# Low parts of the next tokens made one pass ahead and kept in DRAM, and the last tokens turned between the products

### Which function is being tuned?

```python
def _moe2_ref(x, w_gate, w1, w2):          # x 3072x384, w1 8x384x1024, w2 8x1024x384
    ...                                    # P: 8 Sinkhorn rounds on exp(x @ w_gate)
    for e in range(E):
        h = np.maximum(x @ w1[e], 0.0)
        ye = h @ w2[e]
        out += P[:, e:e + 1] * ye
    return out.astype(np.float32)
```

### What was edited?

The low parts of x for the next pass are no longer made at the end of a pass. From the seventh group of a pass on, in every other group, ScalarE makes the high part of one block of the next 1024 tokens, VectorE its low part, and SyncE stores that in DRAM (`xs_dram`). At the end of the pass SyncE loads `xs_lo` from DRAM in five parts, each as soon as the products that read the old one are done. ScalarE still makes `xs_hi` at the end of the pass. The differences of x (`mix_x`) are made in the groups of expert 1 and no longer in those of the last expert.

At the end of the kernel, the outputs of the first 512 of the last 1024 tokens are emptied by ScalarE and VectorE together, and their four transposes stand between and behind the last three triples; those of the second 512 follow.

```diff
+            AHEAD_FROM = 6
+
+            def next_of(g):
+                p, i = GROUPS[g][0], g - first_of(GROUPS[g][0]) - AHEAD_FROM
+                return i // 2 if p < PAIRS - 1 and i % 2 == 0 and 0 <= i < 2 * LX else None
+
+            def next_x(p, i):
+                if i < 3:
+                    return x2T[:, i, tokens_of(p + 1, 0)]
+                return x_mix[:, i - 3] if i < 8 else x2T[:, i - 7, tokens_of(p + 1, 1)]
...
+                    def store_next(p, i):                                    # SyncE
+                        sp.wait_ge(next_lo_done, LX * p + i + 1)
+                        sp.dma_start(xs_dram[p, :, i], next_lo[:].bitcast(F32)).then_inc(next_stored, 16)
+
+                    def load_xs(p, part):
+                        a, b = X_PARTS[part]
+                        if part == 0:
+                            sp.wait_ge(next_stored, 16 * LX * p)
+                        sp.wait_ge(product_done, NM * last_of(p - 1) + X_PART_FREE[part])
+                        sp.dma_start(xs_lo[:, a:b].bitcast(F32), xs_dram[p - 1, :, a:b]).then_inc(xs_loaded[part], 16)
...
+                        if next_of(g) is not None:
+                            store_next(GROUPS[g][0], next_of(g))
+                        if g == last_of(GROUPS[g][0]) and g + 1 < NG:
+                            for part in range(len(X_PARTS)):
+                                load_xs(GROUPS[g][0] + 1, part)
...
-                        pe.wait_ge(xs_lo_done, len(X_PARTS) * p + X_PART_OF[j])
+                        if p == 0:
+                            pe.wait_ge(xs_lo_done, X_PART_OF[j])
+                        elif g == first_of(p):
+                            pe.wait_ge(xs_hi_done, len(X_PARTS) * p + X_PART_OF[j])
+                            for part in range(X_PART_OF[j]):
+                                pe.wait_ge(xs_loaded[part], 16 * p)
...
-                    for g in range(NG + 1):
-                        group(g)
...
+                    for g in range(NG):
+                        group(g)
+                    for n in range(3 * DT):
+                        y_triple(NG - 1, n)
+                    for j in range(QT):
+                        if j < DT:
+                            y_triple(NG - 1, 3 * DT + j)
+                        turn_last(j)
+                    for j in range(QT, PT):
+                        turn_last(j)
...
+                    def next_high(p, i):                                     # ScalarE
+                        act.wait_ge(x_mixed, 5 * (p + 2))
+                        need(act, next_lo_done, LX * p + i)
+                        nc.scalar.activation(next_hi[:], next_x(p, i), ACT.Copy).then_inc(next_hi_done, 1)
...
                         w2s_high(g)
+                        if next_of(g) is not None:
+                            next_high(p, next_of(g))
                         hs_high(g, 0)
...
+                    def next_low(p, i):                                      # VectorE
+                        dve.wait_ge(next_hi_done, LX * p + i + 1)
+                        need(dve, next_stored, 16 * (LX * p + i))
+                        tt(next_lo[:], next_x(p, i), next_hi[:].bitcast(F32), ALU.subtract).then_inc(next_lo_done, 1)
...
-                        if g > 0 and g - 1 == last_of(GROUPS[g - 1][0]):
-                            xs_low(p, 4)
...
                         hs_low(g, 0)
-                        if ends:
-                            xs_low(p + 1, 0)
+                        if next_of(g) is not None:
+                            next_low(p, next_of(g))
                         dve.wait_ge(summed, n)
                         n = plus(g, 3, 3, u3, u2)
...
-                        if ends:
-                            xs_low(p + 1, 1)
...
-                        if ends:
-                            xs_low(p + 1, 2)
-                            xs_low(p + 1, 3)
...
-                        if e == E - 1 and p < PAIRS - 1 and k < 3:
+                        if p < PAIRS - 1 and e == 1 and k < 3:
                             mix_x(p + 1, 2 * k, min(2 * k + 2, 5))
```

More of the change, by code:

```diff
@@ L65, in attention_moe_kernel @@
 def attention_moe_kernel(nc, shape, rk_turned, rkv_rows, w_cols, u_rows, moe_w_gate, moe_w1, moe_w2,
-                         moe2_w_gate, moe2_w1, moe2_w2, out, x_dram, share_dram):
+                         moe2_w_gate, moe2_w1, moe2_w2, out, x_dram, share_dram, xs_dram):
     B, H, S, D = shape
@@ L695, in attention_moe_kernel @@
             w1_mix[1] = sb(late, "w1_mix1", [P, 4, P])
+            next_hi = sb(late, "next_hi", [P, NT], F32R)
+            next_lo = sb(late, "next_lo", [P, NT], F32R)
             hidden_ps = banks[0:4]
@@ L736, in attention_moe_kernel @@
             share_stored = sem(late, "share_stored")
+            next_hi_done, next_lo_done, next_stored = sem(late, "next_hi_done"), sem(late, "next_lo_done"), sem(late, "next_stored")
+            xs_loaded = [sem(late, f"xs_loaded{i}") for i in range(5)]
             y_kept = sem(late, "y_kept")
-            row_turned, row_kept, last_kept = sem(late, "row_turned"), sem(late, "row_kept"), sem(late, "last_kept")
+            row_turned, row_kept = sem(late, "row_turned"), sem(late, "row_kept")
+            last_kept = [sem(late, f"last_kept{i}") for i in range(2)]
+            y_closed, half_kept = sem(late, "y_closed"), sem(late, "half_kept")
             SINKHORNS = 8
@@ L761, in attention_moe_kernel @@
             ring_ps, y_ps = banks[0:2], [banks[2:5], banks[5:8]]
+            LAST_BANKS = [ring_ps[0], ring_ps[1], y_ps[0][0], y_ps[0][1], y_ps[0][2], ring_ps[0], ring_ps[1], y_ps[0][0]]
             def first_of(p):
@@ L1089, in y_triple @@
                             done.then_inc(hs_used, 1)
+                        elif (g, i) == (NG - 1, 3):
+                            done.then_inc(y_closed, 1)
                     def turn_row(g, i):
@@ L1144, in _, with turn_last @@
                     chunks(body)
-                    for g in range(NG + 1):
-                        group(g)
-                    p = PAIRS - 1
-                    for j in range(PT):
-                        pe.wait_ge(y_kept, 2 * DT * (p + 1) if j >= QT else 2 * DT * p + DT)
+                    def turn_last(j):
+                        if j < QT:
+                            pe.wait_ge(y_kept, 2 * DT * (PAIRS - 1) + 2)
+                            pe.wait_ge(half_kept, 1)
+                        else:
+                            pe.wait_ge(half_kept, 2)
+                            pe.wait_ge(y_kept, 2 * DT * (PAIRS - 1) + (4 if j == QT else 5))
                         if j < 2:
                             pe.wait_ge(summed, NM * NG)
-                        bank = ring_ps[j] if j < 2 else (y_ps[0] + y_ps[1])[j - 2]
-                        first = tokens_of(p, 0).start + j * P
+                        elif j >= 5:
+                            pe.wait_ge(last_kept[(j - 5) % 2], (j - 5) // 2 + 1)
+                        first = tokens_of(PAIRS - 1, 0).start + j * P
                         for d in range(DT):
-                            last = nc.tensor.transpose(bank[:, d * P:(d + 1) * P], x2T[:, d, first:first + P], ident[:])
+                            last = nc.tensor.transpose(LAST_BANKS[j][:, d * P:(d + 1) * P], x2T[:, d, first:first + P], ident[:])
                         last.then_inc(row_turned, 1)
+                    for g in range(NG):
[8 more added lines that the diff above has]
+                        turn_last(j)
                 @block.scalar
@@ L1308, in _, with keep_last @@
                     hs_high(NG - 1, 3)
-                    keep_y(PAIRS - 1, 0)
-                    keep_y(PAIRS - 1, 1)
-                    for j in range(1, PT, 2):
+                    def keep_last(j):
                         act.wait_ge(row_turned, PT * (PAIRS - 1) + j + 1)
                         act.wait_ge(stored, 16 * PT * (PAIRS - 1))
-                        bank = ring_ps[j] if j < 2 else (y_ps[0] + y_ps[1])[j - 2]
-                        nc.scalar.activation(rows_out[:, j], bank[:, 0:DM], ACT.Copy).then_inc(last_kept, 1)
+                        nc.scalar.activation(rows_out[:, j], LAST_BANKS[j][:, 0:DM], ACT.Copy).then_inc(last_kept[j % 2], 1)
+                    act.wait_ge(hs_used, 4 * (NG - 1) + 2)
+                    for d in (0, 2):
+                        nc.scalar.activation(x2T[:, d, tokens_of(PAIRS - 1, 0)], y_ps[0][d][:], ACT.Copy).then_inc(y_kept, 1)
+                    keep_last(1)
+                    keep_last(3)
+                    act.wait_ge(y_closed, 1)
+                    nc.scalar.activation(x2T[:, 0, tokens_of(PAIRS - 1, 1)], y_ps[1][0][:], ACT.Copy).then_inc(y_kept, 1)
+                    act.wait_ge(hs_used, 4 * NG)
+                    begin = tokens_of(PAIRS - 1, 1).start
+                    nc.scalar.activation(x2T[:, 2, begin:begin + P], y_ps[1][2][:, 0:P], ACT.Copy).then_inc(y_kept, 1)
```

(28 more changed lines are left out.)

### What does the profiler show before the change?

The page is one execution under the profiler, slowest core; times in us unless marked ns, Lnnn a source line. Parts: engine busy times, 40 slices in busy tenths (PEclk is TensorE's granted clock), DMA queues, the critical chain, the costliest instruction groups (busy, mean ns, idle before and its releaser), DMA issues.

```text
span 2058.8 us, 29831 instructions
## 1 busy us (share of the span) xinstructions
PE 1985.2 (96%) x11092; PEld 1684.7 (82%) x11092; DVE 1429.8 (69%) x2526; ACT 692.9 (34%) x1247; POOL 973.6 (47%) x943
## 2 busy tenths in 40 slices
PE   9984999999999999999999999999999999999996
PEld 7983888899888888888788888888878888888885
DVE  7767777852576776776777776776777767776774
ACT  4550322334243333333433333332343333333332
POOL 9742111256254454445554454455555554454442
PEclk9995898999999999999999999999999999999998
DMA  8732222233022112112122122112112222112110
GB/s 282 237 101 74 77 101 74 96 124 127 1 77 64 57 57 62 57 57 66 54 78 65 57 62 67 47 57 71 58 57 70 64 65 64 57 57 62 57 39 31
DMA packets 70589, 155.85 MB, mean 76 GB/s; under 512 B 6256, under 2 KB 44976, under 8 KB 68144
## 3 DMA queue, kind: packets, MB, share of 16 engines
q1 hardware_dynamic: 65072, 119.35, 18.9%
q0 software_dynamic: 5376, 34.61, 4.7%
HBM read 144.40 MB, written 9.54 MB: 75 GB/s over the span
## 4 chain that ended last, share of the span: by engine, by line
PE 84%; DVE 6%; issue 1%; POOL 1%; ACT 1%; DMA 0%; DVEq 0%; ACTq 0%; POOLq 0%
PE bank L805 80%; PE bank L936 2%; PE bank L886 1%; PE bank L956 1%; DVE reached L1470 1%; DVE w_lo L1398 0%; ACT xs_hi L1254 0%; DMA x_in<-x_dram,home 0%; DVE u L1706 0%; DVE c L1716 0%; DVE slot L1367 0%; DVE hs_lo L1720 0%; POOL out_dram L1909 0%; PE bank L942 0%; DVE c L1706 0%
## 5 line engine op out<-in xcount | busy, mean ns | idle before, releaser
L1892 POOL TENSOR_TENSOR w1s_lo<-w_part,w1s_hi 128x768 fp32r<-128x768 f32 x92 | 171.0, 1859 | 742.0 <-ACT w1s_hi L1236 742.0
L805 PE MATMUL bank<-hs_hi,w2s_hi 128*128 128x512 f32 x1104 | 430.9, 390 | 0.0
L805 PE MATMUL bank<-hs_hi,w2s_lo 128*128 128x512 f32 x1104 | 429.6, 389 | 0.0
L805 PE MATMUL bank<-hs_lo,w2s_hi 128*128 128x512 f32 x1104 | 429.5, 389 | 0.0
L805 PE MATMUL bank<-xs_hi,w1s_hi 128*128 128x512 f32 x1012 | 394.6, 390 | 10.9 <-DVE u L1706 6.9
L805 PE MATMUL bank<-xs_hi,w1s_lo 128*128 128x512 f32 x1012 | 393.8, 389 | 0.0
L805 PE MATMUL bank<-xs_lo,w1s_hi 128*128 128x512 f32 x1012 | 393.8, 389 | 0.0
L1264 ACT ACTIVATE hs_hi<-c 128x512 fp32r<-128x512 f32 x184 | 116.4, 633 | 674.8 <-DVE c L1716 674.8
L1706 DVE TENSOR_TENSOR u<-bank,u 128x512 f32<-128x512 f32 x368 | 244.6, 686 | 118.6 <-PE bank L805 118.6
L805 PEld LDWEIGHTS bank<-hs_hi,w2s_lo 128*128 128x128 f32 x1104 | 207.3, 188 | 42.9
L805 PEld LDWEIGHTS bank<-hs_lo,w2s_hi 128*128 128x128 f32 x1104 | 207.3, 188 | 42.6
(11 more groups left out here) (245 smaller groups left out, 3042.4 us busy)
## 6 DMA issues: line engine op xcount, KB each, us to landing
w_part<-moe_w_dram SPq DMA_DIRECT2D x184, 384.0 KB, 3.5
rows_in<-rkv_rows_dram SPq DMA_DIRECT2D x24, 576.0 KB, 5.3
rkT<-rk_turned_dram SPq DMA_DIRECT2D x24, 512.0 KB, 4.0
share<-share_dram SPq DMA_DIRECT2D x23, 512.0 KB, 3.6
x_dram<-x_rows SPq DMA_DIRECT2D x24, 192.0 KB, 5.2
w_raw<-moe_w_dram SPq DMA_DIRECT2D x2, 1536.0 KB, 6.4
x_in<-x_dram,home POOLq DMA_INDIRECT x24, 3.2
out_dram<-rows_out,home POOLq DMA_INDIRECT x24, 3.3
```

What stands on the lines that cost most here:

```text
L805: done = nc.tensor.matmul(out_tile, a, b, start=first and n == 0, stop=last and n == len(terms) - 1, skip_group_check=True)
L1892: tt(w1s_lo[g % 2][:, 0:2 * DT], w1_part[g % 2][:], w1s_hi[g % 2][:, 0:2 * DT].bitcast(F32), ALU.subtract).then_inc(w1s_lo_done, 1)
```

### How long did it take before?

| | |
|---|---|
| time, median of 3 | 2060.08 us (2058.41 to 2060.7) |
| time of the profiled execution | 2060.81 us |
| its span | 2058.8 us |
| TensorE busy | 1985.2 us, 96% |
| VectorE busy | 1429.8 us, 69% |
| ScalarE busy | 692.9 us, 34% |
| GpSimd busy | 973.6 us, 47% |
| granted TensorE clock, mean | 0.974 |
| chain that ended last | PE 84%, DVE 6%, issue 1%, POOL 1%, ACT 1% |

### What happened to the run time?

Change in run time: -0.49%.

| | before | after |
|---|---|---|
| median | 2058.61 us (2056.84 to 2060.7, 6 runs) | 2048.85 us (2045.5 to 2052.02, 6 runs) |
| time of the profiled execution | 2060.81 us | 2047.14 us |
| its span | 2058.8 us | 2045.4 us |
| TensorE busy | 1985.2 us, 96% | 1980.7 us, 97% |
| VectorE busy | 1429.8 us, 69% | 1459.6 us, 71% |

The ratio is 0.9951, with a 95% interval of 0.9941 to 0.9961: the kernel is faster by 0.49%, or 9.8 us between the medians. VectorE works 29.8 us more, and the time still falls: VectorE is not the bound.

A forecast was written before the change was run, and what follows sets the result against it. It took TensorE, busy 96% of the span, to bound the second mixture. From 2060.1 us, minus 9.6 for pass-end stalls, minus 1.4 at the kernel's end, plus 2.0 for added steps, it forecast 2051 us, range 2047.5 to 2056.5 us.

The forecast's parts named there:

- The stalls at the two pass ends: Where one 1024-token pass ends and the next begins: TensorE waits 9.6 us over two ends; nearly all should go.
- the five low parts as such: At each pass end: VectorE makes five low parts between its sums, so TensorE waits 1.53, 1.39 and 1.86 us.
- The added steps: Mid-group: twenty small steps, each a ScalarE copy and a VectorE subtraction, predicted to cost 2.0 us in all.
- The exception it named: Second pass: the first added step waits for GpSimd's last x mix in the same group, an estimated 1.5 us stall.
- The length of a step: Mid-group: a step of about 1.3 us, 0.63 plus 0.69 us, should be absorbed.
- The argument for the slack: Mid-group: a 2.95 us subtraction already stands there and TensorE first stalls 9 us later, so a step should be absorbed.
- The end of the kernel: Last stores: GpSimd issues eight without a gap, only the first counts; its transpose comes two triples earlier, saving 1.4 us.
- The load of the low parts: Pass end: the last load starts after the pass's last product, but about 7.5 us pass before it is needed.

### Why was the prediction right?

It said 2051 us from 2060.1 us, a fall of 9.0 us or 0.44%; the measured fall is 9.8 us or 0.49%. The main cause is the one it named: TensorE stood still at the two ends of a pass because VectorE made the low parts of x between the sums that empty TensorE's banks. With those low parts left out, the three passes took 11.2 us less, and the kernel after, which makes them ahead and loads them, keeps 8.6 us of that. Of the 2.2 us between the forecast of 2051 us and the 2048.85 us measured, 1.5 us lie in the starting value (2060.1 us from three executions, 2058.6 us from six). Its terms had these sizes:

**The stalls at the two pass ends: predicted 9.6 us, measured 11.2 us.** TensorE, at 96% the bound of the kernel, stood still at each pass end for 1.53, 1.39 and 1.86 us, because VectorE emptied the two ring banks too late while it made the low parts of x. With these subtractions simply left out, the stretch of the three passes fell from 1448.9 to 1437.7 us and no such wait remained. The mechanism was right, the size was low, for the prediction added up the idle times of the trace. A stall costs more than the idle time that is shown: the profile counts it from the modelled end of the matmul before, 0.39 us after its start, while the next one normally starts after 0.227 us, and the matmul behind a stall takes 0.08 us longer until the next start (0.31 instead of 0.227 us). That is 0.25 us a stall and 1.5 us for six: 9.6 + 1.5 = 11.1 us, of the 11.2 us measured.

**What in the low parts did it.** The prediction spoke of the five low parts as such. Most of their price was VectorE's in-order wait for ScalarE's high parts, 1.65 us in front of two of the five: with subtractions of the same size at the same places that wait for no high part, one stall of 1.4 us was left at each end instead of three, and the three passes took 1441.2 us. Taking the waits away gives back 7.7 us, and taking the work away then 3.5 us more; the other order was not run. Up to 3.3 of the 7.7 us, by an estimate from the trace before, are a second effect of the waits: they moved another VectorE operation beside one of GpSimd, where it took 2.32 instead of 0.68 us, ahead of the sum that the third stall waited for.

**The added steps: predicted 2.0 us, measured 2.6 us.** The exception it named (1.5 us, beside 0.5 us for all the rest) is real: in the second pass the first step waits for the last x mix, TensorE stalled 1.43 us there (estimated: 1.5), and with all steps one group later the stretch was 1.7 us shorter. It costs those 1.7 us and not 1.5, for the reason told above of idle times. The rest was 0.9 us, and from a source that the prediction did not name: the x mixes, moved into the first group of the first pass, made a VectorE operation take 1.77 instead of 0.94 us, and a fourth short stall of TensorE, worth 0.8 us, appeared beside the three that this group had before. With only the mixes moved in the kernel before, it appeared as well. The other nineteen steps cost nothing that the trace shows.

**The length of a step: assumed about 1.3 us (0.63 us on ScalarE, 0.69 us on VectorE), measured more, without harm.** The subtraction on VectorE took 2.32 us in the median of the twenty and not 0.69 us, since it falls beside a GpSimd operation:

```profile
768.26 2.29 POOL L1986 TENSOR_TENSOR w2s_lo<-w_part,w2s_hi 128x768 fp32r<-128x768 f32 x1
768.78 2.32 DVE L1786 TENSOR_TENSOR next_lo<-x_mix,next_hi 128x512 fp32r<-128x512 f32 x1
```

It ends at 771.10 us, 0.55 us after the end of the GpSimd operation at 770.55 us, somewhat less than the 0.69 us that one of this size takes alone. The page "SBUF — State Buffer" of the Trainium skill, section "SBUF: two separate sides", states that a VectorE operation with two SBUF inputs and a GpSimd operation that reads SBUF shut each other out for the whole instruction; these rows agree, within 0.14 us. The argument for the slack held all the same: it was that a 2.95 us subtraction of the kernel before stood at that place in a group and the first stall came only 9 us later.

**The end of the kernel: predicted 1.4 us, measured 1.4 us.** The step was that GpSimd issues the eight last stores without a gap, so that only the first counts. With the new end alone the passes were unchanged and the first store came 9.3 instead of 10.7 us after the last product with low parts of x.

**The load of the low parts** was said to fit into the 7.5 us between the last product of a pass and the first that needs its last part. The loads took 3.6 us in the median, at most 4.4 us, and TensorE had no stall at either pass end.

In all: 11.2 - 2.6 + 1.4 = 10.0 us from the traces, 9.8 us from the medians. The prediction forecast 9.0 us. That it came so near is in part luck: its gain at the pass ends was 1.6 us too small and its cost 0.6 us too small, and the two errors offset each other in part.

### What carries over to other kernels?

An engine that works in order and must empty a small ring of banks should not wait for another engine in between: here idle times of 1.65 us in front of work off the main path, with what they set off behind them, stalled the bounding engine more than that work did (7.7 against 3.5 us). Such work can be spread over groups that have slack, even at a higher price (VectorE worked 29.8 us more and the kernel was 9.8 us faster), and the round trip through DRAM cost nothing here, with loads of at most 4.4 us where there were 7.5 us. When a wait is moved or added, ask for exactly what the operation reads: here a step that reads no mix waited for five of them, and that cost 1.7 us.

### What did the runs show of the hardware?

A stall of the matmul stream cost about 0.25 us more than the idle time in the profile, over six stalls of 1.4 to 1.9 us: 9.6 us idle, 11.2 us in the time of the three passes.

The granted clock fell to half, 1.2 GHz, for about 3.4 us right behind three stalls of 1.5, 1.4 and 1.9 us within 13 us, at one of the six pass ends with these stalls that were profiled (two each of the kernel before, of it with the new end alone, and of it with only the mixes moved); at the other five it stayed at 2.4 GHz. Stalls may so cost more in some executions than in others. Why it fell in that execution is open.

In the eight profiled executions the first product with low parts of x began between 578.2 and 582.0 us, with no difference in the code in front of it that would explain it. The granted clock does go with it: its mean from 200 to 400 us was 0.90 where that product began at 582.0 us (the kernel before), 0.91 in the five executions with 580.2 to 580.4 us, and 0.92 in the two with 578.2 and 578.6 us (the kernel after is one). So a change of 1.4 us is seen in the trace, in a stretch that holds it alone, and hardly in single times.
